# Softmax's inverse row sums by way of DRAM: stores, repeating reads, and scaling on GpSimd

## What was changed

The inverse of a pair's row sums (`row_inv`, now one column for each slot) goes to a DRAM tensor in four stores of 4-byte elements and comes back in two reads that repeat it over 64 partitions each. GpSimd multiplies `o_t` by it and takes the low part; ScalarE takes the high part of all 576 columns at once, in slot 6. `o_t` and `row_sum` have two buffers. The transposes of the inverse, `widen`, and VectorE's scaling and low part are gone.

```diff
-SLOT_SPREAD = {2: 0, 4: 1}
-SLOT_WIDEN = 2
-SLOT_X = {3: 0, 5: 1}
+SLOT_X = 6
...
+        inv_rows = nc.dram_tensor("inv_rows", (PAIRS, 2, Q), F32).ap()
+        inv_wide = sb("inv_wide", [P, Q])
+        o_t = [sb(f"o_t{i}", [P, Q]) for i in range(2)]
...   SyncE
+            def spread_inverse(i):
+
+                sp.wait_ge(inv_ready.sem, inv_ready.more())
+                for par in range(2):
+                    k0 = par * (SHARED + 1)
+                    sp.dma_start(inv_rows[i, par, 0:FULL * P].rearrange("(t p) -> p t", p=P),
+                                 row_inv[:, k0:k0 + FULL],
+                                 allow_slow_non_contiguous=True).then_inc(inv_out.sem, 16)
+                    sp.dma_start(inv_rows[i, par, FULL * P:Q].rearrange("(p t) -> p t", t=1),
+                                 row_inv[par * TAIL:(par + 1) * TAIL, SHARED:SHARED + 1],
+                                 allow_slow_non_contiguous=True).then_inc(inv_out.sem, 16)
+                sp.wait_ge(inv_out.sem, inv_out.more(4 * 16))
+                if i > 0:
+                    sp.wait_ge(inv_free.sem, inv_free.more())
+                for par in range(2):
+                    sp.dma_start(inv_wide[par * D:(par + 1) * D, :],
+                                 inv_rows[i, par, :].partition_broadcast(D)).then_inc(inv_in.sem, 16)
...
             for b in range(B):
                 for i in range(H // 2):
+                    if b * NF + i >= 2:
+                        spread_inverse(b * NF + i - 2)
                     load_head(b, i * 2, 0)
                     load_head(b, i * 2 + 1, 1)
+            spread_inverse(PAIRS - 2)
             sp.wait_ge(raw_free.sem, raw_free.more())
-            for _ in range(B):
+            for b in range(B):
                 for n in range(NW):
+                    if b == 0 and n == 2 * WR:
+                        spread_inverse(PAIRS - 1)
                     load_weight(n, n % WR)
...   GpSimd
+            def x_norm(i):
+                pool.wait_ge(folded.sem, folded.more(4))
+                pool.wait_ge(inv_in.sem, inv_in.more(2 * 16))
+                g.tensor_tensor(o_t[i % 2][:, :], o_t[i % 2][:, :], inv_wide[:, :], ALU.mult).then_inc(x_raw.sem, 1)
+
+            def x_lo(i):
+                pool.wait_ge(x_hi_ok.sem, x_hi_ok.more())
+                g.tensor_tensor(xpair(xt_lo, i), o_t[i % 2][:, :], xpair(xt_hi, i).bitcast(F32),
+                                ALU.subtract).then_inc(x_done.sem, 1)
+
+            def split_pair(i):
+
+                if i >= 2:
+                    x_norm(i - 2)
                 split_k(0)
+                if i >= 2:
+                    x_lo(i - 2)
                 for t0, t1 in ((0, 1), (1, 2), (2, FULL)):
                     split_q(0, slice(t0 * P, t1 * P), slice(t0 * P, t1 * P))
...
+            x_norm(PAIRS - 2)
+            x_lo(PAIRS - 2)
             for n in range(B * NW):
                 weight_lo(n % WR)
+                if n == 5:
+                    x_norm(PAIRS - 1)
+                if n == 6:
+                    x_lo(PAIRS - 1)
...   ScalarE
-            def widen():
...
+            def x_hi(i):
                 act.wait_ge(x_raw.sem, x_raw.more())
-                a.copy(xpair(xt_hi, f)[:, part_cols(part)], o_t[:, part_cols(part)]).then_inc(x_hi_ok.sem, 1)
+                a.copy(xpair(xt_hi, i), o_t[i % 2][:, :]).then_inc(x_hi_ok.sem, 1)
...   VectorE
-            def normalise(part):
-
-                dve.wait_ge(inv_full.sem, inv_full.more())
-                cols = part_cols(part)
-                d.tensor_tensor(o_t[:, cols], o_t[:, cols], ps_part(part), ALU.mult).then_inc(x_raw.sem, 1)
-
-            def x_lo(f, part):
...
+                    if k == 1 and i > 0:
+                        if i > 1:
+                            dve.wait_ge(inv_apart.sem, inv_apart.more(4 * 16))
+                        inverse(i - 1)
...   TensorE
-            def spread(part):
-
-                for i, t in enumerate(range(*PARTS[part])):
-                    r = ROWS[t]
-                    inv = inv_wide[0:r, t, :, :].rearrange("p a d -> p (a d)")
-                    done = nc.tensor.transpose(ps_part(part, slice(i * P, i * P + r)), inv, ident[0:r, 0:r])
-                done.then_inc(inv_full.sem, 1)
-
...
-                    if k in SLOT_SPREAD and not first:
-                        if SLOT_SPREAD[k] == 0:
-                            pe.wait_ge(inv_ok.sem, inv_ok.more())
-                        pe.wait_ge(fold_ok.sem, fold_ok.more())
-                        spread(SLOT_SPREAD[k])
```

More of the change, by code:

```diff
@@ L17 @@
 QW = (FULL + 1) * P
-ROWS = [P] * FULL + [TAIL]
 TILES = [(0, t) for t in range(FULL)] + [None] + [(1, t) for t in range(FULL)]
@@ L87, in attention_mlp_program @@
         neg_max = sb("neg_max", [P, NK])
-        row_sum = sb("row_sum", [P, NK])
-        row_inv = sb("row_inv", [P, NT, 2])
+        row_sum = sb("row_sum", [P, 2, NK])
+        row_inv = sb("row_inv", [P, NK])
         row_tmp = sb("row_tmp", [P, NK])
-        inv_wide = sb("inv_wide", [P, NT, 2, D])
-        o_t = sb("o_t", [P, Q])
+        inv_rows = nc.dram_tensor("inv_rows", (PAIRS, 2, Q), F32).ap()
+        inv_wide = sb("inv_wide", [P, Q])
+        o_t = [sb(f"o_t{i}", [P, Q]) for i in range(2)]
         xt_hi = [sb(f"xt_hi{b}", [P, NF, Q], F32R) for b in range(B)]
@@ L185, in attention_mlp_program @@
         pv_full, side_ok, fold_ok = ch("pv_full"), ch("side_ok"), ch("fold_ok")
-        inv_raw, inv_ok, inv_full = ch("inv_raw"), ch("inv_ok"), ch("inv_full")
+        inv_ready, inv_out, inv_in = ch("inv_ready"), ch("inv_out"), ch("inv_in")
+        folded, inv_apart = fold_ok.also(), inv_out.also()
         x_raw, x_hi_ok, x_done = ch("x_raw"), ch("x_hi_ok"), ch("x_done")
-        x_apart = x_raw.also()
+        inv_free, x_gone = x_raw.also(), x_done.also()
         wraw_in = [ch(f"wraw_in{s}") for s in range(WR)]
@@ L275, in split_v @@
                 pool.sem_inc(v_ready.sem, 1)
-            def split_pair():
+            def x_norm(i):
[9 more added lines that the diff above has]
+                    x_norm(i - 2)
                 split_k(0)
+                if i >= 2:
+                    x_lo(i - 2)
                 for t0, t1 in ((0, 1), (1, 2), (2, FULL)):
@@ L307, in _ @@
             pool.sem_inc(v_free.sem, 2)
-            for _ in range(PAIRS):
-                split_pair()
+            for i in range(PAIRS):
+                split_pair(i)
+            x_norm(PAIRS - 2)
+            x_lo(PAIRS - 2)
             for n in range(B * NW):
                 weight_lo(n % WR)
+                if n == 5:
+                    x_norm(PAIRS - 1)
+                if n == 6:
+                    x_lo(PAIRS - 1)
         @blk.scalar
@@ L327, in transposed_hi, with exponent @@
                     a.copy(pt_group(big_hi, k, gi), ps_group(k, gi)).then_inc(t_hi.sem, 1)
-            def exponent(k):
+            def exponent(k, i):
                 act.wait_ge(p_max.sem, p_max.more())
@@ L332, in exponent, with side @@
                 a.activation(p_tile(k), p_tile(k), ACT.Exp, bias=neg_max[:, k:k + 1], scale=-1.0,
-                             accum_out=row_sum[:, k:k + 1]).then_inc(p_exp.sem, 1)
-            def side(par, part):
+                             accum_out=row_sum[:, i % 2, k:k + 1]).then_inc(p_exp.sem, 1)
+            def side(i, par, part):
                 act.wait_ge(pv_full.sem, pv_full.more())
@@ L339, in side, with head_pair @@
                     act.sem_inc(v_free.sem, 1)
+                if i >= 2 and par == 0 and part == 0:
+                    act.wait_ge(x_gone.sem, x_gone.more())
                 mine_, other = slice(par * D, (par + 1) * D), slice((1 - par) * D, (2 - par) * D)
-                a.copy(o_t[mine_, part_cols(part)], ps_part(part)[other]).then_inc(side_ok.sem, 1)
-            def x_hi(f, part):
+                a.copy(o_t[i % 2][mine_, part_cols(part)], ps_part(part)[other]).then_inc(side_ok.sem, 1)
+            def x_hi(i):
                 act.wait_ge(x_raw.sem, x_raw.more())
-                a.copy(xpair(xt_hi, f)[:, part_cols(part)], o_t[:, part_cols(part)]).then_inc(x_hi_ok.sem, 1)
-            def widen():
[L348 to L353, removed]
-                for k in range(NK):
[L356 to L360, removed]
+                a.copy(xpair(xt_hi, i), o_t[i % 2][:, :]).then_inc(x_hi_ok.sem, 1)
+            def head_pair(i):
+                for k in range(NK):
+                    if k in SLOT_FOLD and (SLOT_FOLD[k] == (0, 0) or i > 0):
+                        side(i if SLOT_FOLD[k] == (0, 0) else i - 1, *SLOT_FOLD[k])
+                    if k >= 2 or i > 0:
                         transposed_hi((k - 2) % NK)
-                    exponent(k)
-                    if prev == PAIRS - 2 and 0 <= k - NK + WR:
+                    exponent(k, i)
+                    if i == PAIRS - 1 and 0 <= k - NK + WR:
                         weight_hi(k - NK + WR)
-                    if prev is not None and k in SLOT_SPREAD:
```

(76 more changed lines are left out.)

## The computation

```python
# q, k, v: (2, 8, 1152, 64); attention over queries averaged in pairs (576 for each head)
q_pool = q.reshape(B, H, S // 2, 2, D).mean(axis=3)
scores = (1 / sqrt(D)) * q_pool @ k.T
scores = scores - scores.max(-1)
attn = exp(scores)
attn = attn / (attn.sum(-1) + 1e-9)
x = attn @ v                                  # 1152 tokens x 512
h = x @ w_in                                  # 512 -> 2048
x = (maximum(h, 0) + log1p(exp(-abs(h)))) @ w_out
xn = x / sqrt(mean(x * x) + 1e-6) * rms_g
g = xn @ w_gate                               # 512 -> 1536
y = (g * sigmoid(g) * (xn @ w_val)) @ w_out2  # 1536 -> 512
```

## Baseline

| | value |
|---|---|
| median of 3 runs | 701.16 us (700.75 to 707.14) |
| the profiled execution's own time | 701.0 us, span 699.2 us |
| TensorE matmul busy | 682.2 us (98%) |
| VectorE busy | 381.3 us (55%) |
| ScalarE busy | 370.9 us (53%) |
| GpSimd busy | 354.7 us (51%) |
| chain that ended last | PE 87%, DVE 5%, POOL 4%, ACT 1%, DMA 1% |

### Profiler output for the unedited kernel

How to read it: one execution, slowest core, us unless ns; L and a number is a source line. 1 busy time by engine, 2 the same in 40 slices (tenths; PEclk the granted TensorE clock), 3 DMA queues, 4 the chain that set the end, 5 groups by cost and what they waited for, 6 DMA issues and landing times.

```text
span 699.2 us, 12869 instructions
## 1 busy us (share of the span) xinstructions
PE 682.2 (98%) x5064; PEld 670.2 (96%) x5064; DVE 381.3 (55%) x569; ACT 370.9 (53%) x617; POOL 354.7 (51%) x372
## 2 busy tenths in 40 slices
PE   6989999999999999999999999999999999999998
PEld 6889999999999989999999999999999999999997
DVE  1899998999999885442116555302442115545401
ACT  2778878888887894553225344323554324433320
POOL 5787777777667622343443443444444352534440
PEclk9999999999999999999999999999999999999999
DMA  7246164360715111223231322325233221332211
GB/s 173 68 104 164 27 149 100 72 152 18 170 32 141 61 48 45 77 90 91 76 91 53 101 89 77 105 77 159 76 91 91 76 91 46 106 91 78 87 65 67
DMA packets 28508, 62.51 MB, mean 89 GB/s; under 512 B 3744, under 2 KB 3872, under 8 KB 28448
## 3 DMA queue, kind: packets, MB, share of 16 engines
q1 hardware_dynamic: 27008, 59.26, 30.8%
q10 hardware_dynamic: 1440, 2.43, 1.0%
HBM read 59.31 MB, written 2.36 MB: 88 GB/s over the span
## 4 chain that ended last, share of the span: by engine, by line
PE 87%; DVE 5%; POOL 4%; ACT 1%; DMA 1%; issue 1%; SPq 0%; POOLq 0%; DVEq 0%; ACTq 0%
PE ps L720 21%; PE ps L719 20%; PE ps L722 20%; PE ps L665 8%; PE ps L652 7%; PE ps L642 5%; PE ps L643 5%; DVE prob L471 3%; DMA k_raw<-in_kT 1%; POOL kt L263 1%; PE ps L675 1%; DVE big_lo L478 1%; DVE o_t L501 1%; POOL q_sum L249 1%; POOL qt_lo L253 1%
## 5 line engine op out<-in xcount | busy, mean ns | idle before, releaser
L300 POOL TENSOR_TENSOR w_lo<-k_raw,w_hi 128x512 fp32r<-128x512 f32 x136 | 179.4, 1319 | 263.1 <-ACT w_hi L321 261.0
L720 PE MATMUL ps<-xt_lo,w_hi 128*128 128x288 f32 x640 | 178.5, 295 | 0.0
L719 PE MATMUL ps<-xt_hi,w_hi 128*128 128x288 f32 x640 | 177.7, 293 | 0.7 <-DVE o_t L507 0.7
L722 PE MATMUL ps<-xt_hi,w_lo 128*128 128x288 f32 x640 | 134.7, 291 | 0.0
L321 ACT CAST w_hi<-k_raw 128x512 fp32r<-128x512 f32 x136 | 83.5, 614 | 94.9 <-PE ps L722 90.5
L720 PE MATMUL ps<-big_lo,w_hi 128*128 128x288 f32 x448 | 124.9, 295 | 0.0
L719 PE MATMUL ps<-big_hi,w_hi 128*128 128x288 f32 x448 | 123.8, 292 | 0.0
L719 PEld LDWEIGHTS ps<-xt_hi,w_hi 128*128 128x128 f32 x640 | 120.1, 188 | 0.9 <-issue 0.8
L720 PEld LDWEIGHTS ps<-xt_lo,w_hi 128*128 128x128 f32 x640 | 120.2, 188 | 0.1
L471 DVE TENSOR_SCALAR_CACHE_REDUCE prob<-ps 128x1152 f32<-128x1152 f32 x72 | 97.5, 1355 | 31.4 <-PE ps L643 28.6
L327 ACT CAST big_hi<-ps 128x512 fp32r<-128x512 f32 (+1 forms) x144 | 88.7, 641 | 28.0 <-PE ps L652 26.5
(11 more groups left out here) (67 smaller groups left out, 895.4 us busy)
## 6 DMA issues: line engine op xcount, KB each, us to landing
k_raw<-in_w_stream SPq DMA_DIRECT2D x136, 256.0 KB, 2.5
k_raw<-in_kT SPq DMA_DIRECT2D x32, 288.0 KB, 4.6
q_raw<-in_qT SPq DMA_DIRECT2D x32, 288.0 KB, 6.0
v_raw<-in_v SPq DMA_DIRECT2D x16, 288.0 KB, 7.0
out_x<-prob ACTq DMA_DIRECT2D x8, 288.0 KB, 2.5
ident<-in_eye ACTq DMA_DIRECT2D x1, 64.0 KB, 1.8
gain<-in_rms_g ACTq DMA_DIRECT2D x1, 2.0 KB, 3.9
```

Of the source, the lines that this page charges most:

```text
L300: g.tensor_tensor(w_lo[:, s, :], w_raw[:, s, :], w_hi[:, s, :].bitcast(F32), ALU.subtract).then_inc(pool_self.sem, 1)
L719: mm(dst[:, half], wh, x_h[:, half], start=start, stop=False)
L720: mm(dst[:, half], wh, x_l[:, half], start=False, stop=False)
L722: done = mm(dst[:, half], wl, x_h[:, half], start=False, stop=stop)
```

## Measured

New time over old: 1.029, so slower.

The changed kernel took 723.44 us as the median of 4 runs (722.56 to 724.54), against 703.96 us for the kernel before in the same comparison: ratio 1.029, 95% interval 1.025 to 1.033. The profiled execution has a span of 720.8 us, against 699.2 us.

What follows compares the result with a forecast made beforehand. TensorE, without slack in attention, was taken as the bound: 5 us of transposes and about 3 us of idle time, together 8 us, nothing charged for added work, made 693 us likeliest, 8 times in 10 between 687 and 706.

Steps and rivals of the forecast that it cites:

- taking the five transposes for each pair off TensorE: Attention stage: forty transposes at about 0.127 us are worth 5 us; with about 3 us of idle time, 8 us.
- The idle time in front of the transposes: Attention stage: TensorE waits there for VectorE's fold, 0.4 us for a pair, about 3 us in all.
- GpSimd's two operations on 128x576 elements for each pair: Attention stage: added work priced at 1.43 us per operation, off TensorE's path if short; nothing charged.
- about a microsecond left before the first query tile is needed: Attention stage: first query tile split near 164.5, its scores start at 165.65; one microsecond left, no wait charged.
- stores and reads together take some 9 us: Inverse's trip through DRAM: ready at 173.1, ends near 182, priced by a 2 KB load's 3.9 us.
- the way to slower: SyncE's queue: scattered stores delay next keys; at 18 us each pair waits some 3 us, kernel near 715 us.
- The chance of 0.19: Whole kernel: the chance given to the change making it slower by over 1%.
- the path from the scaling to the first query tile: GpSimd and ScalarE: scaling near 183, keys' split 3 us later, subtraction near 162.8, query split near 164.5; nothing charged.

## Review

### Why the prediction was wrong

The main cause of the slowdown: the inverse is stored to DRAM as 1152 single floats that lie next to each other there and come from different partitions. Those stores take 9.4 us from the first issue, and SyncE waits for them with the next pair's keys and queries behind it in its queue. With one store of 128 rows of 36 bytes in their place, and no order changed, the kernel took 695.5 us, not 723.4 (this version leaves out the reordering of the inverse, and so do the next two); with the same 1152 floats written 64 bytes apart beside that store it took 695.3 us, and with them 4 bytes apart 725.2 us.

Point by point:

- That taking the five transposes for each pair off TensorE is worth about 8 us (5 us of work, 3 us of idle time in front of it): right in size. With the trip and the division left out, the first MLP product started 9.0 us earlier and the kernel took 695.5 us, ratio 0.988. The idle time in front of the transposes came to 4.4 us in the whole trace of the kernel before. No run separates the transposes from the work of ScalarE and VectorE that left with them. The prediction had no term for the MLPs, which then took 3.2 us longer than before.
- That GpSimd's two operations on 128x576 elements for each pair hide, with about a microsecond left before the first query tile is needed: right where the trip is quick. They took 1.4 us each as priced. With the store of 36-byte rows the first query tile was split at 187.2 us and its scores began at 189.0 us, so 1.8 us were left, and TensorE's waits for GpSimd at the scores came to 0.2 us (0.3 us without the trip).
- That stores and reads together take some 9 us, priced by the 3.9 us of a 2 KB load: this is the step that failed. From the first store's issue to the scaling that waits for the reads were 15.6 us (149.93 to 165.52), of which the stores were 9.8 us (149.93 to 159.73). The load that served as price read 16 bytes for each of 128 partitions; it says nothing of stores in which sixteen floats from different partitions fall into the same 64 bytes.
- That the store's wait could cost by holding the next keys in the same queue: named only as the way to slower, with 18 us for the trip, 3 us for each pair and 715 us. This is what happened: 15.6 us for the trip and 3.5 us more for a pair (34.4 us in the mean of two, against 30.9 us). The warning had the price nearly right and the path wrong. The chance of 0.19 was too small, since the sum followed only the path from the scaling to the first query tile and never the other one, in which the stores precede the load of keys and queries. In the chain of the changed kernel those queries land 22 us after the first store is issued (184.18 to 206.35 us), and they close the loop.
- The landing of the loads: the prediction has no term for it, so it stays at 4.6 us for keys, as before. In the changed kernel it was 6.8 us. No single floats are in flight there, since the wait for the stores stands ahead of the loads; the repeating reads and the loads of both heads are issued right behind one another. Without the trip, again with both heads' loads behind one another, it was 5.5 us. Where loads were issued while neighbouring floats were in flight, it was 9.6 us (the version of 708.3 us, whose load of the first head stands ahead of the wait for the stores) and 12.4 us (the same with stores and reads issued by ScalarE, 721.8 us); with 9 rows of 512 bytes it was 4.3 us. Those versions also differ in when the two heads' loads are issued, so not all of the difference belongs to the stores.
- A smaller term, put at nothing: VectorE's 128x9 addition in front of the inverse took 1.84 us (median of eight), where the 128x4 one before took 0.16 us in the pair shown, and it lies in the loop. From the first scores of the pair to the inverse it was 9.3 us, before 7.5 us. It began at 182.06 us while GpSimd's key split ran from 181.20 to 183.87 us, and ended with it:

```profile
181.20 2.67 POOL L285 TENSOR_TENSOR kt<-k_raw,kt 64x1152 fp32r<-64x1152 f32 x1
182.06 1.84 DVE L517 TENSOR_SCALAR row_tmp<-row_sum 128x9 f32<-128x9 f32 x1
```

The Trainium skill, "SBUF — State Buffer", section "Who interferes with whom", says that VectorE and GpSimd share a pair of ports as an exclusive lock, which a `tensor_scalar` can need, so that the later of the two blocks; by that rule 1.8 us is the rest of GpSimd's instruction, and the trace agrees. No run here took this apart by itself. The slowdown does not need it: in the version with floats 4 bytes apart (725.2 us) the addition took 0.22 us in the median, while SyncE's wait for the stores was longer, 11.0 us from issue to its end.

Two single repairs of the order failed and teach why. Loading the first head ahead of the wait for the stores made 753.9 us, as the reads then came late and GpSimd's scaling held up the key split. Moving GpSimd's scaling and subtraction behind the query split alone made 725.5 us. Both together made 714.1 us. With the raw buffers given back earlier as well it was 708.3 us, and with one transpose on TensorE ahead of the store, so that it writes 9 rows of 512 bytes in place of single floats (and is issued behind the first head's load), it was 694.6 us. So the order decides only while the stores are slow: with rows of 36 bytes the order of the changed kernel gave 695.5 us as it stood.

What stays open: where the neighbouring floats lose their time. The DMA engines' records of such a store show 1.4 us of work and then silence, up to the end of the wait at 11.0 us. The Trainium skill, "DMA: Bandwidth & Descriptors", section "Specifications", says that transfers below 512 bytes are done as read-modify-write. That alone does not explain it: pieces of 36 bytes, and of 4 bytes lying 64 apart, are as much below 512, and they landed in 3.6 and 2.9 us. Between 4 bytes and 64 bytes of distance the runs tell only that three floats in a piece of 12 bytes, 384 pieces in all, landed in 3.5 us. Whether neighbours must lie within one short stretch of DRAM, or whether it is enough that 1152 of them go into 4.6 KB (74 KB at 64 bytes, 590 KB at 512), no run tells.

### What to carry to other kernels

Price a DMA by one of the same direction, the same size of pieces and the same distance between them; a small load is no price for a scattered store. Turn the data first so that each partition writes a long contiguous row, even at the cost of a transpose: here one 128x9 transpose for a pair replaced 1152 pieces by 9. Before a wait is put into a queue, list everything that stands behind it, and follow each of those to the engine that needs it; when two loops are nearly equal, opening one of them gains little or, as here, loses (753.9 and 725.5 us against 723.4).

### What the runs showed of the hardware that was not expected

Neighbouring single floats from different partitions, stored to DRAM: 1152 of them in one store took 11.0 us to land in the pair shown, against 2.9 us when 64 bytes apart and 3.1 us when 512 bytes apart (medians of eight stores). SyncE's waits for all eight came to 82.4, 20.0 and 20.3 us.

They also delay DMAs that are issued from another engine's queue: keys issued by SyncE 2 us after such stores by ScalarE were there 14.6 us later (186.31 to 200.89 us). The Trainium skill, "DMA: Bandwidth & Descriptors", section "Queues, rings and completion order", says that a DMA's increment of its semaphore lands only after every earlier write of that DMA engine, across its queues. By that rule a load is not told as landed while older small writes are unfinished. The trace agrees that it is told late, but shows more than the rule says: the load's own packets are slow. DMA activity and rate in 40 slices of 184 to 204 us of that version:

```profile
DMA  0040130900010698989993428863499999999999
GB/s 0 0 4 1 1 3 1 55 0 0 0 9 0 74 74 28 28 28 37 28 28 18 18 9 37 37 65 37 157 369 258 221 249 230 217 230 261 313 203 226
```

From 191 to 194.5 us the engines are busy to 80% or more and move 28 to 74 GB/s; from 198.5 us on, as busy, 203 to 369 GB/s. What holds the packets back is open.

The MLPs' products have two paces at the same granted clock. Window rows of the kernel before and, in the second fence, of the version that turns the inverse first and stores 9 rows of 512 bytes, 694.6 us (window, length, busy time with matmuls in parentheses, clock as the third number from the end):

```profile
287.60:311.60 24.00, 24.00 (x187) 24.00 (x186) 10.66 (x8) 13.25 (x24) 10.34 (x8) 1.00 0.27 87
...
671.60:695.60 24.00, 24.00 (x184) 23.97 (x183) 2.06 (x3) 2.48 (x4) 6.13 (x5) 1.00 0.06 20
```

```profile
277.90:301.90 24.00, 24.00 (x185) 24.00 (x184) 9.52 (x8) 13.17 (x24) 11.95 (x9) 1.00 0.29 80
```

The kernel before shows 187 in 24 us for most of the stage and 184 near its end, the versions with the change about 184 throughout. Some matmul records can be missing from a trace, but the times say the same: the stage from the first MLP product on takes 438.8 to 438.9 us in the changed kernel, without the trip and with the turned inverse, against 435.6 us before. That gives back 3.2 of the 9.0 us gained in attention. The runs of the kernel before lie from 700.4 to 707.3 us, which such a change of pace could make; no run shows that, and the cause of the two paces stays open.
